# The last expert's trip of a routed MLP written out behind a loop of seven, without the work for a next expert

### What does this kernel compute?

```python
logits = x @ w_gate
for idx in np.argsort(-logits.flatten()):          # best pair of token and expert first
    tok, e = idx // E, idx % E
    if assigned[tok] >= 0 or counts[e] >= cap:      # cap = 3072 / 8 = 384
        continue
    assigned[tok] = e; counts[e] += 1
for e in range(E):
    mask = assigned == e
    y[mask] = np.maximum(x[mask] @ w1[e], 0) @ w2[e]
h = y @ w_in                                        # 512 -> 2048
out = (np.maximum(h, 0) + alpha * np.minimum(h, 0)) @ w_out
```

### What does the change do?

ScalarE, VectorE and TensorE get a loop of seven trips and the last trip written out behind it, and SyncE a loop of six. In the written-out trip the search for a next expert, its gather, its transposes, its weight loads and their splits are left out; the rest is in the same order.

```diff
--- before.py
+++ after.py
@@ -855,14 +855,15 @@
 
                 later_loads(0)
                 first_loads(1)
-                with sp.Fori(1, NE) as r:
+                with sp.Fori(1, NE - 1) as r:
                     later_loads(r)
                     sp.wait_ge(t_sc, 16 * CT * r)
                     sp.sem_inc(t_free, 1)
                     first_loads(r + 1)
+                later_loads(NE - 1)
+                sp.wait_ge(t_sc, 16 * CT * (NE - 1))
+                sp.sem_inc(t_free, 1)
                 sp.wait_ge(t_sc, 16 * CT * NE)
-                for n in range(2):
-                    sp.wait_ge(t_ld1[n], 16 * (FC // 2 * NE + 2))
 
             @block.gpsimd
             def _(pool):
@@ -913,12 +914,12 @@
                             split_w1(r, c + 2)
                         split_w2(r, c)
                     for s in range(FC, SLOTS):
-                        if s == GATHER:
+                        if s == GATHER and not last:
                             pool.wait_ge(t_free, r + 1)
                             gather(r + 1)
                         pool.wait_ge(t_gh, GC * r + s - FC + 1)
                         pool.tensor_tensor(hT[1][:, s % 3, :], g32[:, s % 2, :], hT[0][:, s % 3, :].bitcast(F32), ALU.subtract).then_inc(t_gr, 1)
-                        if GATHER <= s < GATHER + 4:
+                        if GATHER <= s < GATHER + 4 and not last:
                             (split_w1, split_w1, split_w2, split_w2)[s - GATHER](r + 1, (s - GATHER) % 2)
                     pool.wait_ge(t_now, r + 1)
                     if last:
@@ -956,7 +957,7 @@
                 hi_w2(0, 1)
                 for c in range(CT):
                     hi_x(0, c, FIRST_X[c])
-                with act.Fori(0, NE) as r:
+                def trip(r, last):
                     for what, s in ORDER:
                         if what == "a" and 1 < s + LAG < FC:
                             act.wait_ge(t_y, used(r, s))
@@ -982,6 +983,8 @@
                             act.wait_ge(t_y, used(r, s - 3))
                             act.wait_ge(t_ga, GC * r + g + 1)
                             act.activation(hT[0][:, s % 3, :], g32[:, s % 2, :], ACT.Copy).then_inc(t_gh, 1)
+                        if last:
+                            continue
                         if (what, s) == ("h", GATHER):
                             hi_w1(r + 1, 0)
                             hi_w1(r + 1, 1)
@@ -994,6 +997,10 @@
                     for c in range(0, CT, 2):
                         act.wait_ge(t_y, used(r, SLOTS - 2, c + 1))
                         act.activation(osb[:, c, :], psY[c][:, :], ACT.Copy).then_inc(t_o[0], 1)
+
+                with act.Fori(0, NE - 1) as r:
+                    trip(r, False)
+                trip(NE - 1, True)
 
             @block.vector
             def _(dve):
@@ -1227,7 +1234,7 @@
                 dve.wait_ge(t_par, 16)
                 dve.tensor_scalar(minus_slope[:], slope[:], -1.0, None, ALU.mult).then_inc(t_tab, 1)
                 dve.wait_ge(t_tab, 2)
-                with dve.Fori(0, NE) as r:
+                def trip(r, last):
                     own[0] = 0
 
                     def at(n):
@@ -1239,9 +1246,9 @@
                             dve.wait_ge(t_free, r + 1)
                             link_loop(dve.tensor_copy(idx_now[:], idx_next[:]), at)
                             dve.sem_inc(t_now, 1)
-                        for k in HALVES[what, s]:
+                        for k in HALVES[what, s] if not last else []:
                             exchange_half(r + (2 if k < NEXT else 1), k, at)
-                        for k in PARTS[what, s]:
+                        for k in PARTS[what, s] if not last else []:
                             exchange(r + (2 if k < NEXT else 1), k, at)
                         if what == "h" and s < FC:
                             dve.wait_ge(t_hh, FC * r + s + 1)
@@ -1254,12 +1261,16 @@
                             for d in range(DC):
                                 dve.wait_ge(t_yh, DC * r + d + 1)
                                 dve.tensor_tensor(yT[1][:, d, :], psY[d][:, 0:CAP], yT[0][:, d, :].bitcast(F32), ALU.subtract).then_inc(t_yr, 1)
-                        if (what, s) in TRANSPOSE:
+                        if (what, s) in TRANSPOSE and not last:
                             lo_x(r + 1, TRANSPOSE[what, s])
-                    assert own[0] == LINKS, own[0]
+                    assert last or own[0] == LINKS, own[0]
                     for c in range(1, CT, 2):
                         dve.wait_ge(t_y, used(r, SLOTS - 2, c + 1))
                         dve.tensor_copy(osb[:, c, :], psY[c][:, :]).then_inc(t_o[1], 1)
+
+                with dve.Fori(0, NE - 1) as r:
+                    trip(r, False)
+                trip(NE - 1, True)
 
             @block.tensor
             def _(pe):
@@ -1374,7 +1385,7 @@
                     keep_warm(6)
                 pe.sem_inc(t_o[0], 2)
                 pe.sem_inc(t_o[1], 1)
-                with pe.Fori(0, NE) as r:
+                def trip(r, last):
                     pe.wait_ge(t_xr, CT * r + CT)
                     for what, s in ORDER:
                         if (what, s) == ("a", 0):
@@ -1382,10 +1393,16 @@
                             pe.wait_ge(t_o[0], 2 * r + 2)
                             pe.wait_ge(t_o[1], r + 1)
                         (hidden if what == "h" else accumulate)(r, s)
+                        if last:
+                            continue
                         for k in SUMS[what, s]:
                             sums(r + (2 if k < NEXT else 1), k)
                         if (what, s) in TRANSPOSE:
                             transpose_x(r + 1, TRANSPOSE[what, s])
+
+                with pe.Fori(0, NE - 1) as r:
+                    trip(r, False)
+                trip(NE - 1, True)
 
 
 # ---- launch: one core; inputs and outputs as the reference has them ----
```

### What did one profiled run look like?

One profiled execution on the slowest core, in us unless ns is written; L12 is line 12 of the kernel. 1 busy time (PEld: TensorE's weight loads), 2 busy tenths in 40 slices (PEclk: granted clock), 3 DMA queues, 4 the chain that ended last, 5 costly groups with the idle time before them and its releaser, 6 DMA issues. The chain is left out here.

```text
span 1128.8 us, 23203 instructions
## 1 busy us (share of the span) xinstructions
PE 1081.6 (96%) x8082; PEld 969.9 (86%) x8082; DVE 649.8 (58%) x1831; ACT 464.5 (41%) x1137; POOL 463.3 (41%) x422
## 2 busy tenths in 40 slices
PE   5999999679999999999999999999999999999997
PEld 4888788569988998898889888988998899889986
DVE  6887877574454546454565456545555564545463
ACT  4777777013324332433343343334332433243333
POOL 2766400036225622562354246324631563246224
PEclk9999999659999999999999999999999999999999
DMA  5888654123011401230222023111301130113012
GB/s 125 211 221 213 180 143 108 23 76 94 10 39 47 121 0 37 60 107 0 64 85 55 19 55 102 28 37 46 103 17 37 46 111 9 37 46 121 0 37 74
DMA packets 135618, 83.26 MB, mean 74 GB/s; under 512 B 83920, under 2 KB 118736, under 8 KB 135568
## 3 DMA queue, kind: packets, MB, share of 16 engines
q1 hardware_dynamic: 128928, 60.86, 20.3%
q0 software_dynamic: 6640, 21.76, 6.2%
HBM read 70.02 MB, written 12.58 MB: 73 GB/s over the span
## 5 line engine op out<-in xcount | busy, mean ns | idle before, releaser
L920 POOL TENSOR_TENSOR hT_lo<-g,hT_hi 128x384 fp32r<-128x384 f32 x128 | 138.8, 1084 | 382.9 <-ACT hT_hi L984 382.7
L1252 DVE SCALAR_TENSOR_TENSOR g<-neg,minus_slope,g 128x384 f32<-128x384 f32 x128 | 87.1, 680 | 186.5 <-ACT neg L981 185.5
L1318 PE MATMUL b_bank<-yT_hi,wi_hi 128*128 128x384 f32 x512 | 176.5, 345 | 0.0
L1320 PE MATMUL b_bank<-yT_hi,wi_lo 128*128 128x384 f32 x512 | 172.3, 336 | 0.0
L1319 PE MATMUL b_bank<-yT_lo,wi_hi 128*128 128x384 f32 x512 | 171.8, 336 | 0.0
L1318 PE MATMUL b_bank<-wo_hi,hT_hi 128*128 128x512 f32 x384 | 154.4, 402 | 0.7
L1320 PE MATMUL b_bank<-wo_hi,hT_lo 128*128 128x512 f32 x384 | 151.7, 395 | 0.0
L1319 PE MATMUL b_bank<-wo_lo,hT_hi 128*128 128x512 f32 x384 | 151.3, 394 | 0.0
L984 ACT ACTIVATE hT_hi<-g 128x384 fp32r<-128x384 f32 x128 | 67.2, 525 | 179.0 <-DVE g L1252 179.0
L980 ACT ACTIVATE g<-b_bank 128x384 f32<-128x384 f32 x128 | 62.5, 488 | 166.9 <-PE b_bank L1320 153.8
L1084 DVE TENSOR_TENSOR onehot<-best,digit_thresholds 128x1536 bf16<-128x1536 f32 (+2 forms) x76 | 127.2, 1689 | 1.3
(11 more groups left out here) (188 smaller groups left out, 2113.8 us busy)
## 6 DMA issues: line engine op xcount, KB each, us to landing
w_stage<-in_moe_w_dram SPq DMA_DIRECT2D x134, 256.0 KB, 3.2
arena<-in_q_dram SPq DMA_DIRECT2D x24, 256.0 KB, 3.7
arena<-in_k_dram SPq DMA_DIRECT2D x24, 256.0 KB, 4.5
arena<-in_v_dram SPq DMA_DIRECT2D x24, 256.0 KB, 3.7
x_rows<-arena SPq DMA_DIRECT2D x24, 256.0 KB, 2.8
stage<-in_moe_w_in_dram POOLq DMA_DIRECT2D x16, 256.0 KB, 4.3
stage<-in_moe_w_out_dram POOLq DMA_DIRECT2D x16, 256.0 KB, 4.1
arena<-in_v_dram SPq DMA_DIRECT2D x16, 32.0 KB, 2.7
```

The costliest lines, as they stand in the source:

```text
L920: pool.tensor_tensor(hT[1][:, s % 3, :], g32[:, s % 2, :], hT[0][:, s % 3, :].bitcast(F32), ALU.subtract).then_inc(t_gr, 1)
L1252: dve.scalar_tensor_tensor(g32[:, s % 2, :], neg[:], minus_slope[:, g:g + 1], g32[:, s % 2, :], ALU.mult, ALU.add).then_inc(t_ga, 1)
L1318: pe.matmul(dst, stat[0], mov[0], start=first, stop=False)
L1320: return pe.matmul(dst, stat[1], mov[0], start=False, stop=last_)
```

### How fast was the old version?

| What | Value |
|---|---|
| time, median of 3 runs | 1129.58 us (1129.44 to 1132.35) |
| the profiled execution: time, span | 1130.59 us, 1128.8 us |
| TensorE busy, of the span | 1081.6 us (96%) |
| VectorE, ScalarE, GpSimd busy | 649.8, 464.5, 463.3 us |
| from 1012.5 to 1121 us (last trip): TensorE, VectorE, ScalarE, GpSimd busy of 108.50 us | 107.77, 57.54, 40.13, 46.48 us |
| granted TensorE clock in that stretch | 1.00 |
| instruction queue q8: packets, MB, share of 16 engines | 28, 0.46, 0.2% |
| instruction queue q14: packets, MB, share of 16 engines | 22, 0.18, 0.1% |

### What was predicted before the run?

TensorE was taken to bound the last trip; 7.3 us of records, scaled to about 6.2 us, plus a few tenths for slower matmuls, moved the end forward 6.2 to 6.6 us, giving 1123.2 us (range 1121.8 to 1126.2).

### Faster or slower?

Faster: a run takes 0.64% less time than it did.

The changed kernel takes 1123.39 us (median of 6 runs, 1122.41 to 1125.47), the kernel before took 1130.17 us on the same chip (6 runs). The ratio is 0.9936, with a 95% interval of 0.9924 to 0.9949: about 6.8 us, or 0.6%, less. The profiled execution's span is 1121.0 us.

A forecast was written before the change was run, and what follows sets the result against it.

The forecast's parts named there:

- 7.3 us of records: TensorE's last trip: counting matmuls 3.8, transposes 1.8, four flag sums 0.7, listing sum 0.8, prefix sums some 0.2 us.
- the share by which a counting burst holds up the next matmul: TensorE's queue: next matmul starts 0.62 us after a burst recorded at 0.76 us; applied to all, about 6.2 us leave.
- the two prefix sums: TensorE's last trip, search for an unused ninth expert: leaving them out was put at some 0.2 us of records.
- the slower first matmul behind each burst: TensorE's last trip: this slowness goes away with the bursts, saving a few tenths of a us more.
- the tail: Copy and three scatters behind the last matmul: stays as long as it is, waiting for copied rows, not the search.
- The fetch of more code: Rival, written-out trip on three engines: ten fetches of about 1.3 us cost 13 us, ending at 1136 us; slower 0.03.
- off the path: Last trip: VectorE's comparisons and the loads and splits for the ninth expert do not affect the time.

### Why was the prediction right?

**What the time came from.** TensorE's queue bounds the last trip, and the matmuls for a ninth expert that no longer stand in it are the gain. With TensorE's matmuls put back alone, on an otherwise unchanged version of the new kernel, the last trip took 106.81 us instead of 100.65 (107.57 before), and the kernel 0.9990 of the time before (0.9980 to 1.0000). That is 6.16 of the 6.92 us by which the change shortened the trip, and it came back with VectorE busy for 17.49 us of the trip, where it had been busy for 57.54. Another 0.46 us came from writing the trip out (107.11 us with all its work kept), and 0.30 us from the work left out on the other engines.

**The size.** The prediction took 7.3 us of records, scaled them by 0.62 to 0.76, the share by which a counting burst holds up the next matmul, and wrote 6.2 us; the product is 5.96 (and the two prefix sums, put at 0.2 us, have records of 0.18 and 0.16). It added a few tenths for the slower first matmul behind each burst and said 1123.2 us; the kernel took 1123.39 us (1130.17 before). The total holds, but two of its terms were off in opposite directions, and in that the closeness is luck. Between the starts of the large matmuls, with the small ones put back against the changed kernel, the small ones take 5.33 us of the queue, less than the share gives: a set of four transposes holds the next matmul up by 0.35 us of its 0.60, and a flag sum mostly by 0.04 of its 0.18. The slower first matmul costs 0.08 to 0.11 us at each of 14 places, 1.31 us together and not a few tenths. Of these 6.64 us, 0.35 are given back (below) and 0.13 go in small differences of pace, which leaves the 6.16. The 0.76 us for the written-out form and the other engines' work, and 0.33 us in the tail, were not in the sum.

**The fetch of more code.** The prediction's rival was that code for a written-out trip has to be fetched, where the loop repeats what is there; it priced ten fetches in TensorE's way at 13 us. With the last trip written out and all its work kept, the kernel took 0.9997 of the time before (0.9987 to 1.0007), and at the seam the last matmul of the loop, one small sum and the first matmul behind it start at 1014.30, 1014.53 and 1014.57 us. More packets in the large instruction queue (32 in the changed kernel and 33 with all work kept, for 28 before) held TensorE up at no place that shows. The Trainium skill, in "Runtime: NRT & Kernel Launch", section "Instruction fetch mechanics", says that each engine fetches its next code while it executes, and that this is mostly hidden. The seam agrees. The same section says that a taken branch to code outside the two pages held forces a fetch before execution goes on. No run here shows that on TensorE: the trip in the loop begins 0.27 us after the last large matmul of the trip before (1012.56 and 1012.29 us), with one small sum in between, and no trace says whether the start of the loop lay outside those pages. What the loop does cost is small: ScalarE starts the first weight split of the trip 2.49 us after the trip's first matmul in the kernel before and 2.39 us in the written-out trip with all work kept, and TensorE's wait for that weight is 0.18 us shorter in the latter. Why ScalarE starts earlier there stays open.

**VectorE's work "off the path".** The prediction put the comparisons, loads and splits for the ninth expert at nothing. This holds nearly for the kernel before and not beyond it: taking them out as well, with TensorE's matmuls kept, shortened the written-out trip by 0.30 us (107.11 to 106.81). With the whole search kept on the other engines and only TensorE's matmuls taken away, the kernel took 0.9983 of the time before (0.9972 to 0.9995), and the trip 104.41 us. TensorE, now 5.13 us ahead, stood for 2.63 us at the last dense chunk, whose slope sat behind a 2.84 us comparison in VectorE's queue, and its last matmuls then ran at a granted clock of 0.54. With those last comparisons left out as well, the wait was gone and the trip took 101.73 us, the kernel 0.9955 (0.9938 to 0.9972). So leaving out the other engines' work saves little by itself, and yet without it more than half of the gain would have been lost: 3.76 of 6.92 us in the trip (104.41 against 100.65), and about three quarters in the time (0.17% saved against 0.64%). The change took both, and so the prediction's sum, which priced only the matmuls, came out; it did not give this reason.

**The tail.** It was to stay as long as it was, and went from 8.67 to 8.34 us, counted from the start of the last matmul. It was 8.72 us with all the work kept and 8.39 us with the matmuls alone put back, so the 0.3 us goes with what was left out on the other engines. Which part of it stays open.

**Given back.** In the changed kernel TensorE starts the last routed accumulation 0.27 us late (0.44 us between two matmuls at 1043.46 us where 0.17 is usual). With the slower matmul behind it that is 0.35 us. The kernel before has no such gap, nor has the version with TensorE's matmuls put back; in the version without the matmuls but with the other engines' work the gap is the same, so it is a wait that the bursts ahead had covered. By the times it is one for GpSimd: the weight load behind the gap starts 0.12 us after a weight split on GpSimd ends, at 1043.87 and 1043.75 us in the changed kernel, at 1043.52 and 1043.40 us in the other.

### What carries over to other kernels?

Where one engine is busy for 99% of a stretch, take the price of a small instruction in its queue from the distance between the starts of its neighbours, not from its record: here a burst took 0.62 us for a record of 0.76 us, plus 0.09 us at the next matmul. Take it for each kind by itself: transposes took 0.35 us of 0.60, a flag sum mostly 0.04 of 0.18. Work on other engines that is nearly free today is so only as long as the busy engine arrives late enough; when its queue is shortened by some microseconds, look for long instructions that stand ahead of its operands elsewhere, and take those out in the same step. A stall near the end can cost more than its length, since the clock that follows it may be lower, as it was once here (0.54, and 0.40 us on the last two starts).

### What was not expected of the hardware?

The same comparison on VectorE (128 x 1536, fp32 in, bf16 out) took 1.76 us at some places, 2.83 us near the end of a trip, and 4.64 to 5.89 us early in it, where GpSimd had split after split to do (1.3 us each). The Trainium skill, "SBUF — State Buffer", section "SBUF: two separate sides", says that VectorE, with two inputs in SBUF, and GpSimd take an exclusive lock on a port that they share, and that the other one blocks for a whole instruction. The times fit in part: 2.83 us is 1.07 us over the undisturbed time, with one split of 1.30 us beside it that had started first, and where a comparison had started first (1035.28 us in the kernel before) it kept its 1.76 us and the split that started in it took 2.48 us. But a comparison can wait for more than one instruction: the one of 5.89 us, from 1020.18 us in the version without TensorE's matmuls and VectorE's last comparisons, saw three splits run from 1020.67 to 1024.45 us before it ended at 1026.07. No run here took the splits away to prove the cause.

TensorE's granted clock did not fall while it stood still: in the version without its matmuls for a ninth expert it was 1.00 in the 3.00 us with 0.37 us of work and in the microsecond after, and 0.54 in the 1.70 us behind that. The slow matmuls come some time after the gap, not at its end.
